# Five block buffers instead of three, and GpSimd's weight forms and low parts in other places

### What does this kernel compute?

```python
def attention(q, k, v, alpha):                 # 4 x 8 heads, 768 steps, head size 48
    for t in range(S):
        state = alpha[:, :, t, :, None] * state + einsum('bhd,bhe->bhde', k[:, :, t], v[:, :, t])
        y[:, :, t] = einsum('bhd,bhde->bhe', q[:, :, t], state)

def experts(x, domain_probs, w1, w2):          # 3072 tokens, 384 wide, 4 experts of 1024
    p = domain_probs / (domain_probs.sum(-1, keepdims=True) + 1e-09)
    for e in range(E):
        out += p[:, e:e + 1] * (np.maximum(x @ w1[e], 0.0) @ w2[e])

def gated(x, w_in, w_out):                     # 2048 hidden columns
    h = x @ w_in
    return (h * np.clip(h + 3.0, 0.0, 6.0) / 6.0) @ w_out
```

### What does the change do?

The fp32 ring of blocks has 5 places instead of 3, the split ring 9 instead of 10. In each group the forms of group q+2 are made at the end of group q (before: those of q+1 at its start); `forms_hi` and `forms_lo` come in two pieces, earlier; the split of block 5 moves to the start of the next group on both engines. The forms and the low parts of x for group 0 are made by GpSimd during the last eight slots of the first part. Which low parts of x fall to VectorE and which to GpSimd is a list by turn, with fewer on VectorE. The low parts of the first part's weights are made in two instructions of 384 columns instead of one of 768. The last group of the experts takes its units in another order.

```diff
-H_RING = 10
-G_RING = 3
+H_RING = 9
+G_RING = 5
...
-UNITS_TURN = ((0, 1), (1, 2), (2, 2), (0, 2), (2, 1), (1, 1), (0, 0), (2, 0), (1, 0))
+UNITS_TURN = ((1, 2), (2, 2), (0, 1), (0, 2), (2, 1), (1, 1), (0, 0), (2, 0), (1, 0))
...
-BY_DVE = 8
...
+LO_DVE = (("P4", "P0", "P13", "P14", "P3", "P7"), ("P4", "P0", "P3", "P7"))
+LO_POOL = tuple(tuple(name for name in SPLITS if name not in dve) for dve in LO_DVE)
...
-            def combine(g, step, out, a, b, op):
-
+            def combine(g, step, out, a, b, op, over=None):
+
+                turn = splits_before(g)
+                if over in LO_POOL[turn]:
+                    dve.wait_ge(b_lo_rest_made, lo_count(LO_POOL, turn, over))
...
-            def forms_hi(g):
-
-                need(act, product_made, NP * (g - 1))
-                act.wait_ge(form_made, FORM_STEPS * (g + 1))
+            def forms_hi(g, part):
+
...
-            forms_hi(0)
+                if g == SLOTS - 4:
+                    forms_hi(0, 0)
+                if g == SLOTS - 3:
+                    forms_hi(0, 1)
             for q in range(GROUPS):
+                if q:
+                    block_hi(q - 1, NB - 1)
...
                 else:
                     keep_sum(q, 0)
                     second_hi(q)
-                keep_sum(q, 1)
+                    if q + 1 < GROUPS:
+                        forms_hi(q + 1, 0)
+                    keep_sum(q, 1)
+                    if q + 1 < GROUPS:
+                        forms_hi(q + 1, 1)
                 keep_sum(q, 2)
                 if of_experts(q):
                     keep_sum(q, 3)
-                    block_hi(q, 0)
-                    forms_hi(q + 1)
-                    for j in range(1, NB):
+                    for j in range(NB - 1):
                         block_hi(q, j)
...
                 if SPLIT_EARLY <= g + SPLIT_AHEAD < SLOTS:
-                    weights_lo(g + SPLIT_AHEAD)
+                    weights_lo(g + SPLIT_AHEAD, 2)
...
-            forms(0)
-            for name in SPLITS[BY_DVE:]:
-                combined_lo(0, name)
-            forms_lo(0)
+                if g == SLOTS - 5:
+                    forms(0)
+                if g == SLOTS - 3:
+                    forms_lo(0, 0)
+                if g == SLOTS - 2:
+                    forms_lo(0, 1)
+                if g >= BUILD_FROM:
+                    for name in (("P2",), ("P11",), (), (), ("P1", "P8"), ("P5",), ("P12", "P9"), ("P6", "P10"))[
+                            g - BUILD_FROM]:
+                        combined_lo(0, name)
+            forms(1)
             for q in range(GROUPS):
-                if q + 1 < GROUPS:
-                    forms(q + 1)
+                if q:
+                    block_lo(q - 1, NB - 1)
                 second_lo(q)
...
-                block_lo(q, 0)
-                block_lo(q, 1)
-                if q + 1 < GROUPS:
-                    forms_lo(q + 1)
-                for j in range(2, NB):
+                else:
+                    if q + 1 < GROUPS:
+                        forms_lo(q + 1, 0)
+                    block_lo(q, 0)
+                    if q + 1 < GROUPS:
+                        forms_lo(q + 1, 1)
+                    block_lo(q, 1)
+                for j in range(2, NB - 1):
                     block_lo(q, j)
+                if q + 2 < GROUPS:
+                    forms(q + 2)
+            block_lo(GROUPS - 1, NB - 1)
```

More of the change, by code:

```diff
@@ L170, with lo_count @@
 SPLITS = tuple(HELD)
-BY_DVE = 8
 X_STEPS = 14
 TURNS = (0, GROUPS_E)
+LO_DVE = (("P4", "P0", "P13", "P14", "P3", "P7"), ("P4", "P0", "P3", "P7"))
+LO_POOL = tuple(tuple(name for name in SPLITS if name not in dve) for dve in LO_DVE)
 def units_of(g):
     return UNITS_TURN if g == GROUPS_E - 1 else UNITS
+def lo_count(lists, turn, name):
+    return sum(len(a) for a in lists[:turn]) + lists[turn].index(name) + 1
 def of_experts(g):
@@ L296, in build @@
         probs = sb_first("probs", [P, 2, EXPERTS, TILE])
-        x_hi = [sb_first(f"x_hi{i}", [P, K3, TILE], F32R) for i in range(FIRST)]
-        x_lo = [sb_first(f"x_lo{i}", [P, K3, TILE], F32R) for i in range(FIRST)]
+        x_hi, x_lo = zip(*[[sb_first(f"x_{part}{i}", [P, K3, TILE], F32R) for part in ("hi", "lo")]
+                           for i in range(FIRST)])
         w_hi = sb_first("w_hi", [P, RING, PC], F32R)
@@ L311, in build @@
         g32 = sb("g32", [P, G_RING, TILE])
-        w1_hi = [sb(f"w1_hi{i}", [P, NP, P], F32R) for i in range(2)]
-        w1_lo = [sb(f"w1_lo{i}", [P, NP, P], F32R) for i in range(2)]
+        w1_hi, w1_lo = zip(*[[sb(f"w1_{part}{i}", [P, NP, P], F32R) for part in ("hi", "lo")] for i in range(2)])
         w2_hi = sb("w2_hi", [P, 2, 2, DM], F32R)
@@ L880, in product @@
                     pe.wait_ge(b_hi_made, NP * turn + at + 1)
-                    if at < BY_DVE:
-                        pe.wait_ge(b_lo_made, BY_DVE * turn + at + 1)
+                    if name in LO_DVE[turn]:
+                        pe.wait_ge(b_lo_made, lo_count(LO_DVE, turn, name))
                     else:
-                        pe.wait_ge(b_lo_rest_made, (NP - BY_DVE) * turn + at - BY_DVE + 1)
+                        pe.wait_ge(b_lo_rest_made, lo_count(LO_POOL, turn, name))
                 if copies:
@@ L1184, in combined_lo @@
                 at, turn = SPLITS.index(name), splits_before(g)
+                if name not in LO_DVE[turn]:
+                    return
                 dve.wait_ge(b_hi_made, NP * turn + at + 1)
@@ L1216, in combinations @@
                     combined_lo(g, "P11")
-                    combine(g, 4, x(2, 2), x(1, 2), x(2, 2), ALU.subtract)
+                    combine(g, 4, x(2, 2), x(1, 2), x(2, 2), ALU.subtract, over="P11")
                     combined_lo(g, "P14")
@@ L1220, in combinations @@
                     x_ready(6)
-                    combine(g, 5, x(1, 2), x(1, 1), x(1, 2), ALU.subtract)
+                    combine(g, 5, x(1, 2), x(1, 1), x(1, 2), ALU.subtract, over="P0")
                 elif part == 4:
                     combined_lo(g, "P3")
-                    combine(g, 6, x(0, 0), x(0, 0), x(0, 2), ALU.subtract)
+                    combine(g, 6, x(0, 0), x(0, 0), x(0, 2), ALU.subtract, over="P3")
                 elif part == 5:
@@ L1228, in combinations @@
                     x_ready(9)
-                    combine(g, 7, x(2, 0), x(2, 0), x(1, 0), ALU.add)
+                    combine(g, 7, x(2, 0), x(2, 0), x(1, 0), ALU.add, over="P7")
                     combine(g, 8, x(0, 2), x(2, 0), x(1, 1), ALU.subtract)
@@ L1235, in combinations @@
                     combine(g, 11, x(2, 2), x(2, 2), x(0, 0), ALU.subtract)
-                    combine(g, 12, x(2, 1), x(2, 1), x(0, 1), ALU.add)
+                    combine(g, 12, x(2, 1), x(2, 1), x(0, 1), ALU.add, over="P13")
                     combine(g, 13, x(2, 1), x(2, 1), x(0, 2), ALU.subtract)
@@ L1530, in combined_hi @@
                 act.activation(combined(b_hi, name), held(g, name), ACT.Copy).then_inc(b_hi_made, 1)
-            def forms_hi(g):
-                need(act, product_made, NP * (g - 1))
-                act.wait_ge(form_made, FORM_STEPS * (g + 1))
+            def forms_hi(g, part):
                 out, half, raw = w1_hi[g % 2], FORMS // 2, raw_of(g)
[L1537 to L1541, removed]
+                if part == 0:
+                    need(act, product_made, NP * (g - 1))
+                    wait_raw(act, g)
+                    act.activation(out[:, FORMS:FORMS + K3, :].rearrange("p k m -> p (k m)"), raw[:, 1, 0:DM], ACT.Copy
+                                   ).then_inc(w1_hi_made, 1)
+                    act.activation(out[:, FORMS + K3, :], raw[:, 0, 2 * P:3 * P], ACT.Copy).then_inc(w1_hi_made, 1)
+                    act.wait_ge(form_made, FORM_STEPS * (g + 1))
+                    act.activation(out[:, 0:half, :], wform[:, 0:half, :], ACT.Copy).then_inc(w1_hi_made, 1)
+                else:
+                    act.activation(out[:, half:FORMS, :], wform[:, half:FORMS, :], ACT.Copy).then_inc(w1_hi_made, 1)
             def keep_sum(q, i):
@@ L1546, in keep_sum @@
                 if i == 0 and q == 0:
-                    act.wait_ge(b_lo_made, BY_DVE)
-                    act.wait_ge(b_lo_rest_made, NP - BY_DVE)
+                    act.wait_ge(b_lo_made, len(LO_DVE[0]))
+                    act.wait_ge(b_lo_rest_made, len(LO_POOL[0]))
                     act.wait_ge(x_step_made, X_STEPS)
@@ L1661, in _ @@
                     block_hi(q, 1)
[L1662 to L1668, removed]
+                    gate_block(q, 2)
+                    gate_block(q, 3)
+                    block_hi(q, 2)
+                    block_hi(q, 3)
+                    gate_block(q, 4)
+                    gate_block(q, 5)
+                    block_hi(q, 4)
+            block_hi(GROUPS - 1, NB - 1)
         @block.gpsimd
@@ L1766, in forms, with forms_lo @@
                 form(g, 4, wform[:, 10, :], wform[:, 10, :], w1[:, 1, :], ALU.subtract)
```

(48 more changed lines are left out.)

### Where does the old version spend its time?

One profiled execution on the slowest core, in us unless ns is written; L12 is line 12 of the kernel. 1 busy time (PEld: TensorE's weight loads), 2 busy tenths in 40 slices (PEclk: granted clock), 3 DMA queues, 4 the chain that ended last, 5 costly groups with the idle time before them and its releaser, 6 DMA issues. The chain is left out here.

```text
span 1446.7 us, 32979 instructions
## 1 busy us (share of the span) xinstructions
PE 1332.2 (92%) x12146; PEld 1070.1 (74%) x12146; DVE 976.9 (68%) x1848; ACT 610.3 (42%) x1335; POOL 983.5 (68%) x1210
## 2 busy tenths in 40 slices
PE   7899999999999999999997899898998986799899
PEld 6787787777777777877775677777777775577677
DVE  7967768777877878787755556565565657555555
ACT  5633434443554433455454433343242334435432
POOL 8876666666667666666538876867777674966752
PEclk9999999999999999999998999999999999999989
DMA  4444333343333443333322101011011100001001
GB/s 155 131 127 123 113 113 105 119 119 113 109 113 112 138 127 106 112 95 94 102 88 77 44 23 66 23 44 44 30 37 44 44 22 22 23 28 38 22 0 66
DMA packets 61068, 112.54 MB, mean 78 GB/s; under 512 B 7152, under 2 KB 31984, under 8 KB 60912
## 3 DMA queue, kind: packets, MB, share of 16 engines
q1 hardware_dynamic: 60912, 110.45, 24.3%
HBM read 105.66 MB, written 4.77 MB: 76 GB/s over the span
## 5 line engine op out<-in xcount | busy, mean ns | idle before, releaser
L1738 POOL TENSOR_TENSOR w_lo<-w_raw,w_hi 128x768 fp32r<-128x768 f32 (+1 forms) x148 | 266.8, 1804 | 225.1 <-ACT w_hi L1505 225.1
L1800 POOL TENSOR_TENSOR h_lo<-g,h_hi 128x512 fp32r<-128x512 f32 x144 | 182.3, 1285 | 139.1 <-ACT h_hi L1579 138.5
L914 PE MATMUL psum<-h_hi,w_hi 128*128 128x512 f32 x432 | 181.3, 420 | 57.6 <-DVE acc L1276 32.6
L1498 ACT ACTIVATE h_hi<-psum 128x512 fp32r<-128x512 f32 (+1 forms) x144 | 84.8, 589 | 337.4 <-DVE psum L1116 264.7
L914 PE MATMUL psum<-h_lo,w_hi 128*128 128x512 f32 x432 | 177.6, 411 | 0.0
L914 PE MATMUL psum<-h_hi,w_lo 128*128 128x512 f32 x432 | 176.7, 409 | 0.0
L867 PE MATMUL psum<-h_hi,w_hi 128*128 128x512 f32 x423 | 173.0, 409 | 1.0 <-DVE result L1154 0.7
L848 PE MATMUL psum<-x_hi,w_hi 128*128 128x512 f32 (+1 forms) x432 | 166.7, 386 | 5.0 <-issue 4.3
L848 PE MATMUL psum<-x_lo,w_hi 128*128 128x512 f32 (+1 forms) x432 | 166.1, 385 | 0.0
L848 PE MATMUL psum<-x_hi,w_lo 128*128 128x512 f32 (+1 forms) x432 | 166.1, 384 | 0.0
L894 PE MATMUL psum<-b_hi,w_hi 128*128 128x512 f32 x360 | 143.4, 398 | 24.5 <-DVE psum L1245 7.9
(11 more groups left out here) (150 smaller groups left out, 2946.5 us busy)
## 6 DMA issues: line engine op xcount, KB each, us to landing
w_raw<-w SPq DMA_DIRECT2D x192, 384.0 KB, 3.1
alpha_q<-qa SPq DMA_DIRECT2D x48, 256.0 KB, 4.0
k_raw<-kk SPq DMA_DIRECT2D x48, 128.0 KB, 3.6
v_sb<-v SPq DMA_DIRECT2D x48, 96.0 KB, 2.8
probs<-prob_scratch SPq DMA_DIRECT2D x12, 256.0 KB, 3.8
probs<-prob_scratch SPq DMA_DIRECT2D x4, 768.0 KB, 4.1
out<-result SPq DMA_DIRECT2D x9, 256.0 KB, 3.1
out<-xa SPq DMA_DIRECT2D x9, 256.0 KB, 2.0
```

Source lines behind the costliest of these rows:

```text
L914: mm = pe.matmul(unit_bank[at % 2], a, x, start=f == 0 and step == 0, stop=f == 1 and step == 2, skip_group_check=True)
L1498: act.activation(h_at(h_hi, x_hi, g)[:, cols], h_bank[g % 2][:, cols], ACT.Relu if g < PLAIN else ACT.Copy).then_inc(hh_made, 1)
L1738: op = pool.tensor_tensor(w_lo[:, g % RING, cols], w_raw[:, g % RAW, cols], w_hi[:, g % RING, cols].bitcast(F32), ALU.subtract)
L1800: pool.tensor_tensor(h2_lo[:, b % H_RING, :], g32[:, b % G_RING, :], hi, ALU.subtract).then_inc(block_lo_made, 1)
```

### How fast was the old version?

| | |
|---|---|
| median of 3 runs | 1451.3 us (1448.83 to 1451.74) |
| profiled execution, own time | 1448.59 us |
| its span | 1446.7 us |
| granted TensorE clock, mean | 0.974 |
| TensorE matmul busy | 1332.2 us (92%) |
| TensorE weight load busy | 1070.1 us (74%) |
| GpSimd busy | 983.5 us (68%) |
| VectorE busy | 976.9 us (68%) |
| ScalarE busy | 610.3 us (42%) |

### Did it help?

The kernel now needs 5.9% less time.

The changed kernel takes 1366.07 us (1365.65 to 1367.2, 4 runs), the kernel before 1451.52 us (1448.83 to 1454.24, 4 runs): a ratio of 0.9412, 95% interval 0.9394 to 0.9431, 85.5 us less. The forecast was 1367 us.

The account below looks back on a forecast made before the run. TensorE was taken to bound the second part, at 0.227 us per matmul. Gains of 41 + 28 + 12 + 3 = 84 us gave 1451 - 84 = 1367 us, with a range of 1349 to 1394 us.

Parts of the forecast that it names:

- the wait: Second part, sixth block: with three fp32 buffers VectorE stands 2.85 us for GpSimd's low part, and TensorE waits 2.02 us.
- The period: Expert groups: GpSimd can follow a period of about 22.5 us; 41 of the 46 us expected back.
- The gated groups: Last groups of the second part: 28 of the 33 us expected back.
- the gates of the last blocks: Last groups: these gates remain a tight chain on ScalarE and VectorE, so only 28 of 33 us come back.
- The place where the parts meet: After 784 us, TensorE stands 7.49 us; forms and low parts made during the last slots should give 12 us back.
- the halves: First part: low weights in halves add GpSimd work, with room there and nearly none on TensorE; counted 0.
- The meeting of the two layers: The other meeting point, near 1194 us: may give 3 us.
- the two large terms: Second part: 41 us from the expert groups and 28 us from the last groups.

### Why was the prediction right, and where its terms were not?

**The main cause.** In the second part the kernel before held only three fp32 blocks, so VectorE could not make a group's last block until GpSimd had made the low part of the third, and GpSimd made the next group's low weights first. VectorE stood 2.85 us in an expert group, its sums came late, and TensorE waited 2.02 us. GpSimd's rows of the kernel before show the order, low weights first, then the low parts of blocks 2 to 5 in one run:

```profile
956.87 1.03 POOL L1776 TENSOR_TENSOR w_lo<-w_raw,w_hi 128x384 fp32r<-128x384 f32 x1
957.84 0.47 POOL L1779 TENSOR_TENSOR w_lo<-w_raw,w_hi 128x128 fp32r<-128x128 f32 x1
958.25 5.01 POOL L1800 TENSOR_TENSOR h_lo<-g,h_hi 128x512 fp32r<-128x512 f32 x4
```

Take that wait away, in either of two ways, and the expert period falls from 25.50 to 22.44 us. With five buffers alone the kernel took 1379.45 us against 1450.85, and with four 1379.8; with GpSimd's and ScalarE's work reordered and the buffers left at three it took 1372.97 us. The changed kernel has both remedies and takes 1366.07 us: they do not add, since either removes nearly all of the wait. With the buffers put back to three, the changed kernel took 1367.5 us, 1.4 us more, which is not resolved. So the prediction had the wait right, and named both the buffers and GpSimd's moved work; it did not say that one of them would do.

**The period.** The prediction took TensorE's own work, 99 matmuls of 0.227 us, as the period that would remain, 22.5 us, and 41 us as the gain of the expert groups. That was right: 22.44 us and, with the first period, 42.0 us. The wait explains 2.02 of the 3.06 us per group. The rest is in the matmuls behind it. Two rows of the chain of waits of the kernel before show them:

```profile
1036.83 5.98 PE psum L914 x18
...
1063.19 4.37 PE psum L914 x18
```

At full speed 18 matmuls take 4.08 us. Behind the wait they took about 5.98 us in six of the 13 periods and 4.37 us in seven, mostly by turns, 1.0 us too many on average. The granted clock was 0.71 in the train of 5.98 us and 1.00 in the one of 4.37 us: in the longer one it stood at the lower of its two levels (1.2 GHz instead of 2.4 GHz) for a part of the time, with eight matmuls in a row starting some 0.43 us apart instead of 0.23. Over the expert groups the granted clock was 0.97 before and is 1.00 after, and no such train is left.

**The gated groups.** Forecast 28 us, measured 27.7. The same ring stood in the way here, at ScalarE's gate of the last block: it waited up to 2.90 us for GpSimd's low part, and TensorE 3.5 us for the sum behind it. The forecast left 5 of 33 us to the gates of the last blocks, and something does stay: in the kernel after TensorE still waits for a sum of VectorE in each of these groups, as its list of waits shows (engine, line, what it waited for, us in total, times, longest):

```profile
PE psum L919 <- DVE xa L1290: 1.9, 6, 0.3
```

That is 0.3 us a group instead of the 3.5 us before; the last five periods are 23.1 us, against 22.44 us of matmuls at full speed.

**The place where the parts meet.** Forecast 12 us for making forms and low parts in the last slots of the first part, measured 12.9 us at the start of group 1. But this term was right partly by luck: two sizes that the prediction did not have cancel. TensorE goes on to the products without the 7.49 us of standing, and group 0 itself is 4.6 us shorter. Against that, the last slots became crowded: from a slot that both kernels have (728.55 us before, 722.74 us after) to the end of the first part's matmuls took 55.25 us before and 60.26 us after, 5.0 us more. It came to that slot 5.8 us early, though, and most of that is the halves: with the halves alone the slot came at 724.51 us, with the work reordered and neither halves nor buffers at 727.36 us. So 7.5 + 4.6 + 5.8 - 5.0 = 12.9 us. The timeline of the kernel after shows the longest stop, GpSimd first, then ScalarE, VectorE and TensorE:

```profile
764.22 0.45 POOL L1768 TENSOR_TENSOR wform<-wform,w_raw 128x128 f32<-128x128 f32 x1
...
764.70 0.74 ACT L1552 ACTIVATE w_hi<-wform 128x640 fp32r<-128x640 f32 x1 [1.16 <-POOL wform L1768]
765.35 0.67 ACT L1496 ACTIVATE gate<-psum,three 128x512 f32<-128x512 f32 x1
...
766.05 0.70 DVE L1127 SCALAR_TENSOR_TENSOR psum<-gate,psum 128x512 f32<-128x512 f32 x1 [3.19 <-ACT gate L1496]
766.66 3.42 DVE L1188 TENSOR_TENSOR xa<-xa 128x512 f32<-128x512 f32 x2
...
770.78 0.47 PE L853 MATMUL psum<-x_hi,w_hi 128*128 128x512 f32 x1 [3.45 <-issue]
```

ScalarE waits for the last form before it may do the gate that stands behind in its list, VectorE waits for the gate, then does two sums of 1.7 us each (0.68 us at other places of the trace), and TensorE stands 3.45 us. That this chain is the cause of all 5.0 us is read from the trace; no run took it apart.

**The halves, the step that was mis-sized.** The prediction counted 0 for cutting the first part's low weights in two, because GpSimd had room there and TensorE "nearly none". It looked at GpSimd's cost, and missed that VectorE's instructions get shorter. Alone, the halves brought 8.7 us (ratio 0.9944, 0.9929 to 0.9959); on top of the five buffers 8.2 us, and with the new order 5.5 us; each of these has some 2 us of noise, so that they differ is not shown. In these traces a VectorE product with two SBUF inputs that started while GpSimd made low weights ended only behind GpSimd's instruction: it took 1540 ns on average for 128 x 128, and 704 ns once GpSimd's instruction was cut in two, while one that reads PSUM stayed at 693 and 692 ns. From 130 to 720 us the busy time of the products that scale q fell from 172.2 to 151.2 us, and in those 590 us TensorE's idle time behind ScalarE's copies of them and behind issue at the score matmuls fell from 12.2 to 8.4 us. The Trainium skill (GPSIMD Engine Reference, section 8. Key points) says that GpSimd shares its SBUF interfaces with VectorE and contends with VectorE instructions of two SBUF inputs. The trace agrees, and its numbers add that the wait lasts to the end of GpSimd's instruction: VectorE's ended 0.15 to 0.17 us after it in all 35 such pairs of those 590 us. At the first product of the second part the kernel with the halves was 5.7 us ahead; the remainder of the 8.7 us is not located. The profiled pair differs by 6.8 us only, because the profiled execution of the kernel before (1448.59 us) was 2.3 us faster than the median beside the halves. That the shorter instructions are what TensorE gained by is read from the traces and fits the 3.8 us of idle time that went; no run tested it in another way than by the halves.

**The meeting of the two layers.** Forecast 3 us, measured 0.3 us worse. The waits there moved and were not removed: TensorE stood 4.05 us at most before and 3.96 us after, and the granted clock of the stretch fell from 0.95 to 0.90. With the five buffers alone the stretch took 70.3 us, longer than the 68.5 us before, and with the reordered work alone 68.8 us. So neither remedy helped here; which of the moved pieces does what no run isolated.

**The sum.** Forecast 41 + 28 + 12 + 3 = 84 us; by the traces 42.0 + 27.7 + 12.9 - 0.3 = 82.3 us; by the medians 85.5 us, as the profiled execution of the kernel before was 2.9 us faster than its median. The total was right because the two large terms were right, with the mechanism behind them. Among the small ones luck helped: 5.8 us of lead from the first part's slots stand against 5.0 us of crowding and 3 us that did not come.

### What carries over to other kernels?

When an engine waits at a ring of buffers, look up which earlier piece of work frees the place it asks for and what stands in front of that work in the other engine's list. One more buffer, or moving that work, can each remove the whole wait, and the second remedy then adds little: here either cure gave over 70 us and both together, with the halves, 85 us, of which the halves brought 5.5 to 8.7. And when two engines share a way to memory, the length of one instruction on the less busy engine is a cost to the other: cutting it in two can help although it adds busy time, as it did here.

### What did the runs show of the hardware?

- A VectorE instruction with two SBUF inputs (128 x 128, fp32) that started during GpSimd's 1.84 us subtraction took 1.56 us and ended 0.16 us after it; in all 35 such pairs from 130 to 720 us the distance was 0.15 to 0.17 us. Cutting GpSimd's instruction into two pieces of 384 columns raised its own time from 1.84 us to 2 x 1.03 us, and still made the kernel 0.56% faster.
- VectorE instructions of 512 columns with one input in PSUM kept their length in both kernels (693 and 692 ns for one, 682 and 681 ns for another), beside the same work of GpSimd.
- A wait of 2.02 us of TensorE cost 3.06 us, because the 18 matmuls behind it took 5.98 or 4.37 us, mostly by turns, instead of 4.08 us. The granted clock was 0.71 in a train of 5.98 us and 1.00 in one of 4.37 us.
